# Recurrent attention in front of two expert layers: state updates moved into each unit's one attention block, their sums in other banks, first value products added on PE, warming matmuls left out

**Trace summary.** The page is one execution under the profiler, slowest core; times in us unless marked ns, Lnnn a source line. Parts: engine busy times, 40 slices in busy tenths (PEclk is TensorE's granted clock), DMA queues, the critical chain, the costliest instruction groups (busy, mean ns, idle before and its releaser), DMA issues.

```text
span 711.0 us, 14575 instructions
## 1 busy us (share of the span) xinstructions
PE 699.2 (98%) x5731; PEld 596.4 (84%) x5731; DVE 337.8 (48%) x797; ACT 174.2 (24%) x306; POOL 201.0 (28%) x256
## 2 busy tenths in 40 slices
PE   8899999999999999999999999999999999999998
PEld 5699999999998888888888888888878888788886
DVE  6876676767422233141314142432465455645454
ACT  1231111111133111231111321213342324422232
POOL 8797565545434000350000420003500003400000
PEclk9999999999999999999999999999999999999999
DMA  8836643444154000140000320001400002001011
GB/s 227 233 116 191 204 113 101 129 134 121 38 183 130 0 0 0 44 133 0 0 0 0 88 88 0 0 0 37 140 1 1 0 0 66 22 1 44 1 43 44
DMA packets 26398, 47.53 MB, mean 67 GB/s; under 512 B 4160, under 2 KB 15728, under 8 KB 26224
## 3 DMA queue, kind: packets, MB, share of 16 engines
q1 hardware_dynamic: 26352, 46.89, 22.4%
HBM read 43.31 MB, written 2.38 MB: 64 GB/s over the span
## 4 chain that ended last, share of the span: by engine, by line
PE 95%; DVE 3%; ACT 1%; issue 1%; POOL 0%; DVEq 0%
PE psW L806 11%; PE psW L808 10%; PE psW L807 10%; PE psH L806 8%; PE psH L807 8%; PE psH L808 8%; PE psA L808 6%; PE psA L807 6%; PE psA L806 6%; PE psY L863 4%; PE psY L808 4%; PE psY L806 4%; PE psY L807 4%; PE psA L839 4%; PE psY L875 1%; PE psY L850 1%
## 5 line engine op out<-in xcount | busy, mean ns | idle before, releaser
L407 POOL TENSOR_TENSOR w_lo<-raw,w_hi 128x768 fp32r<-128x768 f32 x48 | 90.2, 1894 | 351.7 <-ACT w_hi L699 351.7
L806 PE MATMUL psW<-h_hi,w_hi 128*128 128x512 f32 (+1 forms) x384 | 138.2, 360 | 1.9 <-DVE h_lo L668 1.9
L808 PE MATMUL psW<-h_hi,w_lo 128*128 128x512 f32 (+1 forms) x384 | 134.1, 349 | 0.0
L807 PE MATMUL psW<-h_lo,w_hi 128*128 128x512 f32 (+1 forms) x384 | 134.0, 349 | 0.0
L806 PE MATMUL psH<-x,w_hi 128*128 (+1 forms) x324 | 111.3, 344 | 0.0
L807 PE MATMUL psH<-x,w_hi 128*128 (+1 forms) x324 | 110.8, 342 | 0.0
L808 PE MATMUL psH<-x,w_lo 128*128 (+1 forms) x324 | 110.7, 342 | 0.0
L806 PEld LDWEIGHTS psW<-h_hi,w_hi 128*128 128x128 f32 x384 | 72.3, 188 | 15.0 <-issue 2.7
L808 PEld LDWEIGHTS psW<-h_hi,w_lo 128*128 128x128 f32 x384 | 72.4, 188 | 9.4
L807 PEld LDWEIGHTS psW<-h_lo,w_hi 128*128 128x128 f32 x384 | 72.4, 188 | 9.2
L628 DVE SCALAR_TENSOR_TENSOR h_lo<-psA,h_hi 128x512 fp32r<-128x512 f32 x36 | 24.9, 692 | 102.1 <-ACT h_hi L721 102.1
(11 more groups left out here) (112 smaller groups left out, 1014.5 us busy)
## 6 DMA issues: line engine op xcount, KB each, us to landing
raw<-in_w_units SPq DMA_DIRECT2D x48, 384.0 KB, 3.1
arena<-in_rows SPq DMA_DIRECT2D x20, 288.0 KB, 2.8
arena<-in_v_l SPq DMA_DIRECT2D x20, 240.0 KB, 3.6
arena<-p_scratch SPq DMA_DIRECT2D x1, 2304.0 KB, 8.6
out<-acc SPq DMA_DIRECT2D x9, 256.0 KB, 2.1
arena<-in_k_t SPq DMA_DIRECT2D x20, 112.0 KB, 2.0
arena<-in_r_t SPq DMA_DIRECT2D x20, 112.0 KB, 2.5
arena<-in_rows SPq DMA_DIRECT2D x40, 48.0 KB, 2.8
```

The costliest lines, as they stand in the source:

```text
L407: nc.gpsimd.tensor_tensor(w_lo[:, f, :], raw[:, f % RAW, :], w_hi[:, f, :].bitcast(F32), ALU.subtract).then_inc(w_done, 1)
L806: pe.matmul(o, a_hi, b_hi, start=start, stop=False, skip_group_check=True)
L807: pe.matmul(o, a_hi, b_lo, start=False, stop=False, skip_group_check=True)
L808: return pe.matmul(o, a_lo, b_hi, start=False, stop=stop, skip_group_check=True)
```

**Old kernel.**

| | before |
|---|---|
| median of 3 runs | 712.65 us |
| the profiled execution's own time | 712.83 us |
| its span in the profile | 711.0 us |
| mean granted TensorE clock | 0.997 |
| PE busy | 699.2 us (98%) |
| VectorE busy | 337.8 us (48%) |
| GpSimd busy | 201.0 us (28%) |
| ScalarE busy | 174.2 us (24%) |
| PE busy in 24 to 36 us | 9.91 of 12.00 us |
| PE busy in 130 to 200 us | 70.00 of 70.00 us |

**Reference program.**

```python
def _attn_ref(r, k, v, w, u):                 # 2 batches, 8 heads, 768 tokens, 48 channels
    state = np.zeros((B, H, D, D), dtype=np.float32)
    for t in range(S):
        kt, vt, rt = (k[:, :, t], v[:, :, t], r[:, :, t])
        cur = np.einsum('bhd,bhe->bhde', u[None] * kt, vt)
        y[:, :, t] = np.einsum('bhd,bhde->bhe', rt, state + cur)
        state = w[None, :, :, None] * state + np.einsum('bhd,bhe->bhde', kt, vt)

def _moe_ref(x, domain_probs, w1, w2):        # 1536 tokens, 384 wide, 4 experts of 1024
    p = domain_probs / (domain_probs.sum(-1, keepdims=True) + 1e-09)
    for e in range(E):
        out += p[:, e:e + 1] * (np.maximum(x @ w1[e], 0.0) @ w2[e])

def _moe2_ref(x, w_in, w_out):                # 384 -> 2048 -> 384
    h = x @ w_in
    g = np.where(h > 0.0, h, np.exp(np.minimum(h, 0.0)) - 1.0)
    return g @ w_out

# x = attention, reshaped to 1536 x 384; then _moe_ref, then _moe2_ref
```

**Patch.** The sums of the updates go to the two `psW` banks (up to unit 4) or to the two `psA` banks, no longer to the bank of the outputs. `update` moves out of the expert's steps: after unit 4's start it stands between `local` and `output`, before that ahead of `local`; `local` waits for the evacuation of the unit before and no longer for the states. The products with the states come after both chunks, each behind the state that it reads (`carried`), and `scores` of the next unit wait for all states. VectorE's order follows: the states come last but one, behind keys, queries and dot products of later units. In the first six units PE adds the two value products by two matmuls each, where GpSimd added them and PE transposed the sum. The evacuation of units 1 and 2 is one instruction instead of two, the first tail moves wait for three units instead of one, and `keep_warm` is gone.

```diff
+ADDED_BY_PE = 6
-        vv = sb("vv", [P, 2, 2, D2])
-        vq = sb("vq", [P, 2, 2, 2, HP])
+        vv = sb("vv", [P, 2, 2, 2, 2, HP])
         def heads_of(u):
-            split = 0 < u < GP or u % GP == GP - 1
+            split = u % GP == GP - 1
         def added(u, i):
-            bank, at = (psY, TW) if not odd else (psW2[0], 0) if u <= LAG else (psA[0], LW)
+            bank, at = (psW2[odd], 0) if u <= LAG else (psA[odd], LW)
         def load_nat(v):
-                    sp.wait_ge(vq_done, old + 1)
+                    sp.wait_ge(vv_done, 2 * old + 2)
         def move_tail(t):
-                sp.wait_ge(xlo_done, GP * t + (GP - 1 if t else 1))
+                sp.wait_ge(xlo_done, GP * t + GP - 1)
         def values(v):
+                if v >= ADDED_BY_PE:
+                    wait(pool, vv_done, 2 * v + 2)
+                    ...
+                    nc.gpsimd.tensor_tensor(now, now, old, ALU.add).then_inc(vq_done, 1)
         # VectorE
-            for u in range(KS):
-                ... evacuate(u - 1), mask, mask, states(u), queries(u + 1), sums,
-                ... low_step(j), dots(u + 1), low_step(j + 1), keys(u + 2)
+            queries(1)
+            for u in range(LAG):
+                if u:
+                    evacuate(u - 1)
+                mask(2 * u)
+                mask(2 * u + 1)
+                states(u)
+                if u == 1:
+                    gates()
+                dots(u + 1)
+                keys(u + 2)
+                queries(u + 2)
+            for u in range(LAG, KS):
+                ... evacuate(u - 1), mask, mask, sums, keys(u + 2), low_step(j),
+                ... queries(u + 2), dots(u + 1), states(u), low_step(j + 1)
         # PE
         def update(u):
                 pe.wait_ge(ks_done, u + 1)
-                if u >= 1:
-                    pe.wait_ge(st_done, states_to(u - 1))
-                    pe.wait_ge(xlo_done, u)
                 if u > LAG:
-                    pe.wait_ge(am_done, 2 * u + 1)
+                    pe.wait_ge(am_done, 2 * u + 2)
         def local(a):
                 if c == 0:
-                    pe.wait_ge(vq_done, u + 1)
-                    pe.wait_ge(st_done, states_to(u))
+                    if u:
+                        pe.wait_ge(xlo_done, u)
+                    if u < ADDED_BY_PE:
+                        pe.wait_ge(vv_done, 2 * u + 2)
+                    else:
+                        pe.wait_ge(vq_done, u - ADDED_BY_PE + 1)
+                if u < ADDED_BY_PE:
+                    pe.matmul(y, v_now, ident[:, :], start=(c == 0), stop=False, skip_group_check=True)
+                    pe.matmul(y, v_old, ident[:, :], start=False, stop=False, skip_group_check=True)
+        def carried(u):
+                pe.wait_ge(r0_done, u + 1)
+                for i in range(PARTS):
+                    s, c = part(u, i), i // 2
+                    if s:
+                        if i:
+                            pe.wait_ge(st_done, states_to(u, i - 1))
+                        ... (the product with the state, as in output before)
         # one unit on PE
-                if u < NU:
-                    update(u)
-                if 0 < u < LAG:
-                    keep_warm(LW)
-                    keep_warm(LW // 2)
                 ...
                 if u < NU:
+                    if u < LAG:
+                        update(u)
                     local(2 * u)
                     local(2 * u + 1)
+                    if u >= LAG:
+                        update(u)
                     output(2 * u)
                     output(2 * u + 1)
+                    carried(u)
                     if u + 1 < NU:
+                        pe.wait_ge(st_done, states_to(u))
                         scores(2 * u + 2)
                         scores(2 * u + 3)
-                    if 0 < u < LAG:
-                        keep_warm(256)
```

More of the change, by code:

```diff
@@ L385, in _ @@
             sp.wait_ge(o_mm, NA)
-            sp.wait_ge(vq_done, NU)
+            sp.wait_ge(vv_done, 2 * NU)
             sp.dma_start(pb, p_scratch[TOK // P:, :].rearrange("(o r) t -> o (r t)", o=1).broadcast_to(
@@ L443, in values @@
                 wait(pool, q_done, v + 1)
+                if v >= 2:
+                    wait(pool, o_mm, 2 * v - 2)
                 for a in range(2):
                     nc.gpsimd.tensor_tensor(
-                        vv[:, a, :, :].rearrange("p c (h d) -> p (c h) d", d=D),
+                        vv[:, b, a, :, :, 0:D].rearrange("p c h d -> p (c h) d"),
                         rows(V_BEFORE if a else V_NOW, home(v)).rearrange("p c (h d) -> p (c h) d", d=D),
@@ L449, in values @@
                         ALU.mult).then_inc(vv_done, 1)
[L450 to L456, removed]
+                if v >= ADDED_BY_PE:
+                    wait(pool, vv_done, 2 * v + 2)
+                    now, old = [vv[:, b, a, :, :, 0:D].rearrange("p c h d -> p (c h) d") for a in range(2)]
+                    nc.gpsimd.tensor_tensor(now, now, old, ALU.add).then_inc(vq_done, 1)
             for b in range(EARLY):
@@ L582, in _ @@
             nc.vector.memset(am[:, :, :], 0.0).then_inc(warm, 1)
-            nc.vector.memset(vq[:, :, :, :, :], 0.0).then_inc(padded, 1)
+            nc.vector.memset(vv[:, :, :, :, :, D:HP].rearrange("p b a c h d -> p (b a c h) d"), 0.0).then_inc(padded, 1)
             link(nc.vector.memset(pw[:, :, 0:1], 1.0))
@@ L597, in _ @@
             keys(1)
-            for u in range(KS):
-                if 1 <= u <= NU:
+            queries(1)
[11 more added lines that the diff above has]
+            for u in range(LAG, KS):
+                j = 2 * (u - LAG)
+                if u <= NU:
                     evacuate(u - 1)
@@ L603, in _ @@
                     mask(2 * u + 1)
-                    states(u)
-                if u + 1 < NU:
-                    queries(u + 1)
                 t, r = divmod(u - LAG - 1, GP)
@@ L609, in _ @@
                     sums(t)
[L610 to L615, removed]
                 if u + 2 < NU:
                     keys(u + 2)
-                if u == 1:
-                    gates()
+                if j < JS:
+                    low_step(j)
+                if u + 2 < NU:
+                    queries(u + 2)
+                if u + 1 < NU:
+                    dots(u + 1)
+                if u < NU:
+                    states(u)
+                if j < JS:
+                    low_step(j + 1)
             dve.wait_ge(w0_free, 2 * TG)
@@ L796, in warm_up @@
                 for i in range(n):
[L797 to L802, removed]
+                    pe.matmul((psW2 + psA)[i][:, :], flat[:, 0:P], flat[:, 0:512], start=True, stop=True)
             def three(o, a_hi, a_lo, b_hi, b_lo, start, stop):
@@ L845, in local @@
                 u, c, t, g = chunk(a)
-                y = psY[:, c * CH:(c + 1) * CH]
+                y = even_odd(psY[:, c * CH:(c + 1) * CH])
+                v_now, v_old = [vv[:, u % 2, k, c, :, :].rearrange("p h d -> p (h d)") for k in range(2)]
                 if c == 0:
-                    pe.wait_ge(vq_done, u + 1)
-                    pe.wait_ge(st_done, states_to(u))
-                pe.matmul(even_odd(y), vq[:, u % 2, c, :, :].rearrange("p h d -> p (h d)"), ident[:, :],
-                          start=(c == 0), stop=False, is_transpose=True, skip_group_check=True)
+                    if u:
[7 more added lines that the diff above has]
+                    pe.matmul(y, v_old, ident[:, :], start=False, stop=False, skip_group_check=True)
+                else:
+                    pe.matmul(y, v_now, ident[:, :], start=(c == 0), stop=False, is_transpose=True,
+                              skip_group_check=True)
             def output(a):
@@ L862, in output @@
                         rows = slice(HB * hd, HB * (hd + 1))
[L863 to L871, removed]
+                        pe.matmul(second(y[HP * hd:HP * hd + D, :], b),
+                                  vl[home(u)][rows, (l * 2 + c) * D:(l * 2 + c + 1) * D],
+                                  am[rows, a % 2, l * HB:(l + 1) * HB],
+                                  start=False, stop=False, skip_group_check=True)
+            def carried(u):
+                g = u % GP
+                pe.wait_ge(r0_done, u + 1)
+                for i in range(PARTS):
+                    s, c = part(u, i), i // 2
+                    y = psY[:, c * CH:(c + 1) * CH]
                     if s:
+                        if i:
+                            pe.wait_ge(st_done, states_to(u, i - 1))
                         for hd in range(2):
                             rows = slice(HP * hd, HP * hd + D)
-                            mm = pe.matmul(y[rows, SC * i:SC * (i + 1)], st[rows, g, s % (PARTS + 1), :],
-                                           r0[rows, u % 2, c * CH + SC * i:c * CH + SC * (i + 1)],
+                            mm = pe.matmul(y[rows, SC * (i % 2):SC * (i % 2 + 1)], st[rows, g, s % (PARTS + 1), :],
```

(13 more changed lines are left out.)

**After the run.** The kernel needs nearly the same time, 0.34% more.

The changed kernel takes 714.03 us (median of 12 runs, 712.25 to 715.59) against 711.72 us (12 runs, 710.25 to 713.32): a ratio of 1.0034, 95% interval 1.0024 to 1.0045. It is slower by 0.34%, about 2.4 us.

The account below looks back on a forecast made before the run. A serial ScalarE, VectorE and PE chain was taken to bound units 1 to 3, PE time or a new wait the later ones; 712.65 - 3.5 - 0.2 = 708.95, say 709.0 us, range 704.8 to 713.2 us.

Parts of the forecast that it names:

- the early units: Units 1 to 3: update and scores beside a shrunken evacuation save about 1.5 us each, 4.5 us in all.
- unit 4: Units 4 and 5: GpSimd's splits and PE's second matmul lose 1 us of the early gain, leaving 3.5 us.
- PE's saving: Later units: update inside the attention block saves up to 0.17 us a unit, 3.4 us in 20 units.
- The step that failed: Later units: PE tied to loads and products at about 8 us; saving eaten except in last units, 0.2 us.
- The case named as the strongest way to slower: Later units: scores' wait for states costs 0.4 us net in each of 20, 8 us, giving 717 us; slower 0.19.

**Why the prediction was wrong.**

**The outcome.** The kernel became 2.4 us slower because the new order on VectorE puts the states of a unit behind the dot products of the next, and these wait for GpSimd's products of rows that come by DMA; PE's scores wait for the states. PE lost 9.1 us in such waits over units 5 to 22. In the profiles the first four units gained 5.46 us, unit 4 gave 3.65 us of it back, and units 8 to 22 lost 3.95 us against the kernel before. With only the states and the dot products exchanged on VectorE the kernel took 710.55 us, and with only the rows asked for earlier 708.67 us, against 714.03 us; with the states ahead of keys, queries and dot products and the rows asked for earlier the waits were gone, and units 8 to 22 took 117.1 us instead of 125.6 us, and 121.6 us before the change (the whole kernel 710.06 us, since a wait for GpSimd's weight splits came in their place). The loads in the new order made the kernel before faster too, 710.20 us instead of 711.93 us, which is open; but its units 8 to 22 took 121.0 us, hardly less than before, while in the changed kernel the same order took them from 125.6 to 120.5 us.

**Right: the early units.** An estimate of 4.5 us for units 1 to 3 stood against 5.46 us by the scores of unit 4. The update beside the evacuation and the single evacuation instruction did what was forecast. The 5.46 us is a difference of single executions: another profile with the old early units stood at 33.51 us there instead of 35.77 us, which would leave 3.2 us. So the term's size is confirmed only to within some 2 us.

**Mis-sized: unit 4.** 1 us was set down for GpSimd's splits and the second matmul; unit 4 lost 3.65 us. The tail moves were not priced: they now start after three units instead of one, PE waited 2.26 us for them, and then ran about 3 us at the half clock. With the old start of the moves the clock stayed full and unit 4 took 8.39 instead of 10.14 us; a wait of 1.32 us stayed, since PE comes to the expert's first step some 5 us earlier than before, and the second matmul cost 0.67 us. Yet the old start alone took 713.51 us, no clear difference, because PE met the loop of loads that much earlier; with the waits for states removed as well, the lead of 1.5 us stayed to the end.

**Mis-sized: PE's saving.** An update inside the attention block was to save up to 0.17 us a unit. The units without a wait took 7.77 us instead of 8.10 us, a saving of 0.33 us. With the products by states behind both chunks, PE also changes less often between kinds of work; how the 0.33 us divides was not measured.

**The step that failed.** The prediction saw that the states come behind the dot products and that PE becomes "tied to the loop of loads and products, which runs at about PE's present pace of 8 us", and took the tie as neutral: the saving is eaten, apart from 0.2 us, and nothing more. The tie came; the pace set down for the loop was wrong. Before, the loop averaged 8.05 us a unit, from 7.3 to 8.8 us, and PE took 8.10 us without meeting it, since GpSimd's value products lay ready about 3.5 us ahead of their use (149.08 against 152.59 us in unit 18). After, the loop averaged 8.53 us where PE's own work took 7.77 us: 0.76 us a round, 10.6 us in 14 rounds, of the size of the 9.1 us that PE waited. At 8.05 us the same sum gives 3.9 us, an estimate, and PE would have stayed near its old pace, as was forecast.

In that loop a product on GpSimd releases loads, and the landed rows let GpSimd begin the next round. Its part on GpSimd stayed 2.9 us, while the part from the releasing product to the landed rows went from 5.16 to 5.63 us. Why the loads took longer was not settled; in four of the 14 rounds the queue was held a microsecond or more longer at one of the loads, which the traces don't explain. With the same queue of loads the loop averaged 8.44 us where the states also stood behind the dot products (old start of the tail moves) and 8.10 us where they stood ahead, so the longer loop went with the new order in the profiles taken; that the order caused it is not shown.

The case named as the strongest way to slower, a wait for the states of 0.4 us net in each of 20 units, is what came in kind, at a smaller net size: in units 8 to 22 the waits cost 8.5 us (125.6 against 117.1 us without them), PE's own saving gave back 4.5 us (121.6 us before), and some 4 us net were left, about 0.26 us a unit.

**What to carry to other kernels.**

Before an engine's order is changed, ask of each call that moves up what it waits for, and who waits for the calls that it overtakes: here the dot products' wait of 1.54 us in unit 9 was handed on to the states behind them and to PE. Where a change ties an engine to a loop that had run beside it with a reserve, the loop's pace becomes the engine's, and the pace read before the change may not hold: 8.05 us became 8.53 us here, against 7.77 us of PE's own work. A gain ahead of such a tie is lost there, so that a part of a change can measure as nothing until the tie is cut.

**What the runs showed of the hardware.**

The view of waits hid the cause. For PE it lists these waits for states in the changed kernel (total us, times, longest):

```profile
PE psY L892 <- DVE st L538: 1.5, 3, 0.9
...
PE psY L892 <- DVE st L535: 0.8, 2, 0.6
```

That is 2.3 us, where the spacing of starts shows 9.1 us: the ends of matmuls are modelled, so that a short wait can disappear under the matmul before it. In unit 9 the view shows 0.26 us, where the stretch from the first output matmul to the scores took 0.92 us longer than in units 6 and 7.

In the changed kernel the clock fell after a wait of 2.26 us in unit 4, first at 1.00 for some 1.4 us and then at 0.50 to 0.53 until about 37.2 us. The Trainium skill says on its page "TensorE: Matmul & The Clock Gate" (Part 1: The HAM clock gate) that an idle engine runs at 1.2 GHz and gets 2.4 GHz back by activity; the two levels agree with 0.50 and 1.00 here. In two other runs with the late moves it fell to 0.50 as well, after waits of 2.42 and 2.12 us; in the two runs with early moves PE waited 1.32 and 1.77 us at the same place and the clock stayed at 1.00.

Single executions also differ in the first units: with the states exchanged, PE stood 3.16 us in unit 3 with no cause that the profile shows.
